# Four moves in one attention kernel: a scaling split between two engines, two subtractions later, and one matrix product moved to the end of each step

**Profiler page.** The page is one execution under the profiler, slowest core; times in us unless marked ns, Lnnn a source line. Parts: engine busy times, 40 slices in busy tenths (PEclk is TensorE's granted clock), DMA queues, the critical chain, the costliest instruction groups (busy, mean ns, idle before and its releaser), DMA issues. The chain is left out here.

```text
span 1051.4 us, 19004 instructions
## 1 busy us (share of the span) xinstructions
PE 1014.1 (96%) x6540; PEld 788.5 (75%) x6540; DVE 689.2 (66%) x1570; ACT 631.6 (60%) x1340; POOL 88.0 (8%) x134
## 2 busy tenths in 40 slices
PE   6889999999999999999999999999999999999995
PEld 2256666666665789988988989888877888888884
DVE  7987878787888897766757657668753442632321
ACT  6987777777777685666556656567732432732421
POOL 0000000000000000000100100101023231331221
PEclk9999999999999999999999999999999999999998
DMA  7772252522412530010000100201115351631111
GB/s 222 257 261 58 62 177 63 168 71 74 142 52 94 183 111 1 31 31 31 18 14 31 31 1 31 81 31 47 51 51 206 121 195 40 214 101 41 36 40 36
DMA packets 62094, 92.15 MB, mean 88 GB/s; under 512 B 24486, under 2 KB 29990, under 8 KB 61990
## 3 DMA queue, kind: packets, MB, share of 16 engines
q1 hardware_dynamic: 56806, 79.32, 22.8%
q0 software_dynamic: 4192, 11.07, 3.2%
q10 hardware_dynamic: 1008, 0.61, 0.2%
HBM read 66.19 MB, written 25.73 MB: 87 GB/s over the span
## 5 line engine op out<-in xcount | busy, mean ns | idle before, releaser
L1009 PE MATMUL score<-dl_xt,dl_weights 128*128 128x384 f32 x1152 | 219.9, 339 | 0.0
L1009 PEld LDWEIGHTS score<-dl_xt,dl_weights 128*128 128x128 f32 x1152 | 202.1, 188 | 8.5 <-issue 3.0
L574 ACT ACTIVATE at_prob<-at_neg,at_negmax 128x576 f32<-128x576 f32 (+1 forms) x160 | 123.6, 773 | 54.1 <-DVE at_negmax L657 40.2
L1169 ACT ACTIVATE dl_val<-score 128x384 f32<-128x384 f32 x96 | 47.1, 490 | 131.1 <-PE score L1009 129.2
L1261 DVE SCALAR_TENSOR_TENSOR dl_sq<-dl_sq,dl_val 128x384 f32<-128x384 f32 x96 | 53.6, 558 | 99.3 <-ACT dl_sq L1171 99.0
L657 DVE CUSTOM_DVE_ANT_0 at_neg<-score,at_bias 128x576 f32<-128x576 f32 (+1 forms) x160 | 114.1, 749 | 2.2 <-PE score L420 1.7
L1816 PE MATMUL o_acc<-dl_weights,ex_ht_hi 128*128 128x512 f32 x336 | 108.9, 405 | 0.8 <-ACT ex_y_sb L1904 0.8
L1786 PE MATMUL score<-dl_weights,ex_xt_hi 128*128 128x512 f32 x336 | 105.7, 396 | 0.0
L435 PE MATMUL o_acc<-at_prob_t,at_v_nat 128*64 128x512 f32 (+1 forms) x320 | 85.7, 616 | 1.2 <-DVE at_o_sb L693 1.2
L428 PEld LDWEIGHTS pt_b<-id_sb,at_prob 128*128 128x128 f32 (+1 forms) x320 | 32.0, 140 | 63.5 <-ACT at_prob L574 48.1
L1479 POOL DMA_INDIRECT slot_dram<-slot_rows,slot_i x18 | 17.8, 989 | 727.1 <-DVE slot_i L1342 723.4
(11 more groups left out here) (222 smaller groups left out, 1987.8 us busy)
## 6 DMA issues: line engine op xcount, KB each, us to landing
dl_raw<-in_moe_w SPq DMA_DIRECT2D x12, 1024.0 KB, 7.0
ex_raw_b<-in_moe_w SPq DMA_DIRECT2D x8, 1024.0 KB, 5.6
at_bias<-bias_dram SPq DMA_DIRECT2D x3, 2304.0 KB, 9.6
bias_dram<-at_prob SPq DMA_DIRECT2D x20, 288.0 KB, 2.1
at_k_all<-in_k SPq DMA_DIRECT2D x16, 288.0 KB, 3.4
at_q_all<-in_q SPq DMA_DIRECT2D x16, 288.0 KB, 4.0
at_v_nat<-in_v SPq DMA_DIRECT2D x16, 288.0 KB, 3.1
bias_dram<-at_rows_sb SPq DMA_DIRECT2D x16, 288.0 KB, 3.7
```

What stands on the lines that cost most here:

```text
L574: nc.scalar.activation(prob[n % 2][0:m, c, :], neg[c][n % 2][0:m, :], ACT.Exp, bias=negmax[c][n % 2][0:m, 0:1], scale=-1.0, accum_out=tota ...
L1009: last = nc.tensor.matmul(h_ps[m % NHB][:, 0:CN], w[f // KT][:, k, fc], x[c % 2][:, k, :], start=k == 0 and n == 0, stop=k == KT - 1 and n ...
```

**Starting point.**

| | before |
|---|---|
| time, median of 3 | 1053.6 us (1052.85 to 1053.79) |
| profiled execution, its own time | 1053.64 us |
| its span in the profile | 1051.4 us |
| TensorE busy, whole span | 1014.1 us (96%) |
| VectorE, ScalarE busy, whole span | 689.2 us (66%), 631.6 us (60%) |
| 0 to 62 us (bias): TensorE, VectorE, ScalarE busy | 45.8, 55.2, 48.7 us |
| 100 to 300 us (attention): TensorE, VectorE, ScalarE busy | 199.5, 159.6, 148.6 us |
| granted TensorE clock in both | 1.00 of full |

**Computes.**

```python
B, H, S, D = 4, 8, 576, 64; hidden = 32
psi_rel = log1p(abs(pos[:, None] - pos[None, :]))
psi_i = log1p(maximum(pos[:, None], 1.0))
h = maximum((psi_rel / psi_i)[..., None] @ w1 + b1, 0)   # S x S x 32
scores = q @ k.T / sqrt(D) + (h @ w2).transpose(2, 0, 1)
scores = scores - max(scores, -1)
attn = exp(scores); attn = attn / (sum(attn, -1) + 1e-9)
x = attn @ v                # then the dense and the routed layer
```

**Patch.** The scaling of `dist_sb` is split: VectorE scales columns 512 to 1147, ScalarE columns 0 to 511, which only sets from the fifth on read. ScalarE also makes `upper`. Of the five low parts of the first pair, VectorE makes three among the features, the fourth behind all features, and the fifth behind the first step's bias additions; TensorE no longer waits for all five ahead of the last set. In attention, the one slot of the values product stands behind all turns of the step, where it stood between those into `pt_a` and those into `pt_b`.

```diff
--- before.py
+++ after.py
@@ -212,7 +212,8 @@
 
         w1_in, b1_in, psi_in, dist_in = sem("w1_in"), sem("b1_in"), sem("psi_in"), sem("dist_in")
         w2_zeroed, w2_rep_in, w2_in, scale_in = sem("w2_zeroed"), sem("w2_rep_in"), sem("w2_in"), sem("scale_in")
-        dist_scaled, b1_negated, bounds_set = sem("dist_scaled"), sem("b1_negated"), sem("bounds_set")
+        dist_scaled, rest_scaled, b1_negated = sem("dist_scaled"), sem("rest_scaled"), sem("b1_negated")
+        lower_set, upper_set = sem("lower_set"), sem("upper_set")
         shift_done, shift_zeroed, shift_read = sem("shift_done"), sem("shift_zeroed"), sem("shift_read")
         table_in = sem("table_in")
         feat_v, feat_a = sem("feat_v"), sem("feat_a")
@@ -255,6 +256,9 @@
             if s < SETS - 2:
                 return [score[s % 2][:, half, 0:HALF] for half in range(2)]
             return [bank[:, 0:HALF] for bank in ((pt_a, pt_b) if s == SETS - 2 else (o_acc, misc))]
+
+        FIRST_SETS = 4
+        REST = DIST0 - (4 * FIRST_SETS - 1) * GQ
 
         def window(s, c):
             return dist_sb[:, DIST0 - (4 * s + c) * GQ:DIST0 - (4 * s + c) * GQ + S]
@@ -395,7 +399,6 @@
                     pe.wait_ge(acc_read, s - 1)
                 if s == SETS - 1:
                     pe.wait_ge(shift_read, 2)
-                    pe.wait_ge(lo_done, NP)
                 for half in range(2):
                     for c in range(4):
                         last = nc.tensor.matmul(acc(s)[half][c * 32:(c + 1) * 32, :], w2_blk[:, :],
@@ -496,10 +499,6 @@
                 for j in range(MID):
                     last = turn_prob(pt_a, j * P, n, j)
                 last.then_inc(pta_done, 1)
-                if t == QT - 1:
-                    values_main(g, 0)
-                elif real(g - 1):
-                    values_main(g - 1, t + 1)
                 pe.wait_ge(prob_done[1], n + 1)
                 if n:
                     pe.wait_ge(ptb_read, n)
@@ -512,6 +511,10 @@
                 if t == QT - 1 and real(g - 1):
                     values_rest(g - 1, misc, REM)
                 turn_prob(misc, 0, n, MID).then_inc(mid_done, 1)
+                if t == QT - 1:
+                    values_main(g, 0)
+                elif real(g - 1):
+                    values_main(g - 1, t + 1)
             for c in range(2):
                 pe.wait_ge(neg_done[c], QT * PAIRS_A)
             misc_free(PAIRS_A, 0)
@@ -577,10 +580,19 @@
 
             act.wait_ge(shift_zeroed, 1)
             nc.scalar.activation(shift[0][:, :], shift[0][:, :], ACT.Relu).then_inc(table_in, 1)
+            act.wait_ge(table_in, 1)
+            act.wait_ge(b1_in, 16)
+            act.wait_ge(psi_in, 16)
+            nc.scalar.activation(upper[:, :], psi_sb[:, :], ACT.Identity, bias=shift[0][:, 0:1], scale=b1c[:, 0:1]).then_inc(upper_set, 1)
+            act.wait_ge(w1_in, 16)
+            act.wait_ge(dist_in, 16)
+            nc.scalar.activation(dist_sb[:, 0:REST], dist_sb[:, 0:REST], ACT.Identity, bias=shift[0][:, 0:1],
+                                 scale=w1c[:, 0:1]).then_inc(rest_scaled, 1)
             act.wait_ge(dist_scaled, 1)
-            act.wait_ge(bounds_set, 2)
+            act.wait_ge(upper_set, 1)
             feature(0)
             feature(1)
+            act.wait_ge(rest_scaled, 1)
             act.wait_ge(shift_done, 1)
             act.wait_ge(table_in, 1)
             nc.scalar.activation(shift[1][:, :], o_acc[:, 0:1], ACT.Identity).then_inc(shift_read, 1)
@@ -707,18 +719,21 @@
             dve.wait_ge(b1_in, 16)
             nc.vector.tensor_scalar(neg_b1[:, :], b1c[:, :], -1.0, None, ALU.mult).then_inc(b1_negated, 1)
             dve.wait_ge(psi_in, 16)
-            nc.vector.tensor_scalar(upper[:, :], psi_sb[:, :], b1c[:, 0:1], None, ALU.mult).then_inc(bounds_set, 1)
             dve.wait_ge(b1_negated, 1)
-            nc.vector.tensor_scalar(lower[:, :], psi_sb[:, :], neg_b1[:, 0:1], None, ALU.mult).then_inc(bounds_set, 1)
+            nc.vector.tensor_scalar(lower[:, :], psi_sb[:, :], neg_b1[:, 0:1], None, ALU.mult).then_inc(lower_set, 1)
             dve.wait_ge(w1_in, 16)
             dve.wait_ge(dist_in, 16)
-            nc.vector.tensor_scalar(dist_sb[:, :], dist_sb[:, :], w1c[:, 0:1], None, ALU.mult).then_inc(dist_scaled, 1)
+            nc.vector.tensor_scalar(dist_sb[:, REST:DISTW], dist_sb[:, REST:DISTW], w1c[:, 0:1], None, ALU.mult).then_inc(dist_scaled, 1)
             dve.wait_ge(dist_scaled, 1)
-            dve.wait_ge(bounds_set, 2)
+            dve.wait_ge(lower_set, 1)
             for s in range(SETS):
+                if s == FIRST_SETS:
+                    dve.wait_ge(rest_scaled, 1)
                 features(s)
-                if s - 4 in EARLY:
+                if s - 4 in EARLY and EARLY[s - 4] < NEEDED[0]:
                     low(0, EARLY[s - 4])
+            for r in range(NEEDED[0], NP - 1):
+                low(0, r)
             for g, t in STEPS:
                 n = g * QT + t
                 m = rows(t)
@@ -726,6 +741,7 @@
                     add_bias(n + 1, 0)
                     add_bias(n + 1, 1)
                 if not real(g):
+                    low(0, NP - 1)
                     continue
                 if t == 0 and g >= 2:
                     dve.wait_ge(rem_done, g - 1)
```

**Forecast.** VectorE was taken as fullest in the bias part, TensorE as nearly always busy in attention. 3 to 4 us from attention plus 0.7 us of the bias part, about 4 us, gave 1049.5 us, range 1041 to 1059 us.

**Outcome.** About level: a run takes 0.16% less time than it did.

| | before | after |
|---|---|---|
| time, median | 1053.82 us (1052.44 to 1056.52) | 1051.72 us (1050.49 to 1053.49) |
| ratio, 95% interval | | 0.9984 (0.9978 to 0.9991) |
| profiled execution's own time, span | 1053.64 us, 1051.4 us | 1051.14 us, 1049.3 us |
| TensorE busy, 0 to 62 and 100 to 300 us | 45.8, 199.5 us | 45.9, 196.4 us |
| ScalarE busy, 100 to 300 us | 148.6 us | 145.1 us |

The kernel became 0.16% faster: a real gain by its interval, and half of the 4 us that were forecast. In the attention stretch TensorE was busy for 199.5 of 200 us and now for 196.4: it has begun to stand idle.

A forecast was written before the change was run, and what follows sets the result against it.

The forecast's parts named there:

- the 4 us that were forecast: Whole kernel: 3 to 4 us from attention plus 0.7 us of the bias part, about 4 us gained.
- the start of the bias part gives nothing: Start of bias part: VectorE's lighter start only lengthens its 0.56 us wait for TensorE to free a feature buffer.
- 0.7 us from the low parts at the end of the bias part: End of bias part: two low parts leave the queue ahead of the last features, attention begins some 0.7 us sooner.
- joined turns save 0.15 us: Attention, TensorE: values interrupting the turns cost about 0.15 us a step, which the new order takes away.
- 80 x 0.15 = 12 us: Attention, by TensorE alone: 0.15 us saved in each of 80 steps, 12 us, not all expected to arrive.
- 0.04 to 0.05 us a step: Attention: gain taken as left after TensorE's bare waits for ScalarE's second exponential, 3 to 4 us in all.
- can lag a few tenths of a microsecond behind the other two engines without harm: Attention: TensorE's lag behind the other two engines does no harm, since VectorE rarely waits for scores.
- The ring named in the forecast: Attention: exponential, turns, values, scores and back to the exponential; now holds the values, about as long as two steps.

**Why the prediction was wrong.**

**What the time came from.** The kernel went from 1053.82 to 1051.72 us, 0.16%, where 4 us were forecast. The main cause is that the values product behind all turns gives nothing in the middle pairs of heads. In the first three of a pair's five steps, a step falls from 3.38, 3.39 and 3.44 us to 3.24, 3.24 and 3.23, together 0.5 us, and in the last two it rises from 3.38 to 3.46 and from 3.92 to 4.34 us, together 0.5 us. There ScalarE's exponential comes too late for the second turns, which the values no longer cover, and in the fifth step the new order itself saves nothing. A pair takes 17.51 us in both kernels. With the product moved only in the first three steps the kernel took 1045.8 us.

**Right: the start of the bias part gives nothing.** The forecast was that VectorE's earlier start would end in a longer wait. It did, 0.81 us against 0.56, and with the change of that start alone the kernel took 1052.9 us beside 1053.5, a difference not clear of noise.

**Right in size: 0.7 us from the low parts at the end of the bias part.** The first turn of attention came 1.02 us sooner, 0.09 us of it from an earlier first product. By itself this move brought only 0.34 us in its trace, so the agreement may owe something to scatter between executions.

**Right for four steps of five: joined turns save 0.15 us.** The first three steps became shorter by 0.14, 0.15 and 0.21 us, and the fourth, once its stall is taken away, by 0.17 us (3.21 against 3.38). The Trainium skill's TensorEngine Tiling (Array Packing), Key Properties, says that changing the tiling mode drains TensorE. In these steps the trace fits this: the turns use the whole array and the values half of its columns, and with the product moved one such change fewer is made. It fits again where the remainder product of the fifth step, which has the mode of the values, was put beside them in their old place: two changes fewer, and the step fell from 3.92 to 3.77 us. But the number of changes does not give the price. In the fifth step the moved values save one change as well, and there the new order is no cheaper. No run shows the drain itself.

**Wrong: that saving in all 80 steps, 80 x 0.15 = 12 us.** This is the step that failed. Of the 12 us the forecast gave 8 to 9 up to waits before the second turns, and so kept 0.04 to 0.05 us a step; for a pair, 0.75 us saved and some 0.5 lost. Measured net from the second pair to the fifteenth: 0.13 us over 70 steps, 0.00 us a step. The loss came out much as allowed. The exponential of head 1 came too late in the two steps that follow the three high parts of a pair's third step, and TensorE stood bare for 0.26 us in step four and at least 0.29 us in step five: when ScalarE's high or VectorE's low parts were cut short, the 0.75 us from the first to the second turns of step four became 0.49, and the 0.61 us of step five 0.32 to 0.36. That the size agrees is partly luck, since no row of the forecast gave it. What fell short is the saving in the fifth step, the one of 64 rows with the remainder product. Where 0.15 us were forecast, its new order costs up to 0.13 us (0.42 us longer in all, less the stall). The last turn takes 0.21 us ahead of the values and 0.01 ahead of the scores, and the short turns have little to give back: before, the values already started 0.33 us after the first of them. Some 0.06 us come back in the step after it, which takes 3.24 us where step five ends with the values and 3.30 where it does not. This one step accounts for most of the distance to the forecast of 1049.5 us: with values and remainder side by side behind its turns, the stall still in it, it took 4.04 us instead of 4.34, and the kernel 1049.9 us.

**Wrong too: TensorE "can lag a few tenths of a microsecond behind the other two engines without harm".** It can in steps one to three, where the second turns start 0.49 us after the first and wait for nothing. In steps four and five it stood still for 0.26 and at least 0.29 us, and nothing behind them made this up.

**Why the average misled.** The forecast read one step and the sum of waits over 300 us and spread both over 80 like steps. The five steps of a pair do not carry like work: the third makes three high and three low parts, the fifth has 64 rows and the remainder product. The weight loader's 42.2 us of waits for the exponential over 52 occasions did tell that the second turns leaned on the cover of the values; it did not tell in which steps the exponential would be early enough without it, and those are the three where the move pays. The trace of before held a sign: counted from a step's first turn, the exponential of head 1 ended after 0.35, 0.69, 0.63, 0.89 and 0.82 us in the five steps, latest in the last two. In the changed kernel it ended 0.61 us after the first turn in step four and 0.46 in step five, and in the first three as a rule no later than 0.15 us after it. The ring named in the forecast was right. It runs through both engines: cutting ScalarE's high parts or VectorE's low parts short removed the stall of step four alike (3.14 and 3.21 us against 3.46). The Trainium skill's TensorE: Matmul & The Clock Gate, Architectural detail, has ScalarE and VectorE work off their queues strictly in order; the trace of the changed kernel agrees, as in a fourth step the scores were done at 209.74 us and the bias addition started at 210.32, behind the low parts and the scaled output.

**Not seen: the end of attention.** From the last pair on to the dense layer's first product the changed kernel takes 21.73 us against 23.12. The first four steps of this pair, which makes no high and low parts for a next one, give 0.55 us. The other 0.84 us come behind them. Before, TensorE waited there 0.63 us ahead of the values and 0.97 us ahead of the turned inverses, both for VectorE's copies; with the values behind all turns it waited 0.50 us for the exponential and 0.30 us for VectorE's scaled output. With the values moved and the bias part left alone the kernel took 1052.5 us beside 1053.4 and had the same end. Without this and the bias part the change would be worth nothing.

**What would have been the better change.** The values last only in steps one to three, and the remainder beside the values in step five, took 1042.5 us, ratio 0.9893 (0.9878 to 0.9908); with the last pair in the full order 1042.1 us, which the times do not tell apart.

**What to carry to other kernels.**

A filler between two dependent pieces of work, here the values between two groups of turns, costs time at its edges and buys cover. Whether to move it is decided step by step: take it out only where the input it covers for is already there, and keep it where the step before is heavier. Read every step of a period before an average is spread over them, and put like products side by side, which here gave 0.15 us in each fifth step with no loss in the others.

**What was not expected of the hardware.**

Putting ScalarE's exponential ahead of the high parts in the third and fourth of the five steps of a pair cost some 30 us. In the profiled execution attention took 35 us longer than in the changed kernel. About 20 us of it are longer waits, 0.4 us in each fourth step and 0.9 in each fifth. The other 15 us are the clock. In one fifth step TensorE stood idle for 0.22 and 0.89 us, its mean granted clock was 0.75 of 2.4 GHz, the values took 1.97 us instead of 1.08 and the step 6.74 us. Fifth steps that kept the full clock took 5.28 us with the same two waits, so these waits alone do not settle when the clock falls. The surplus over 5.28 us adds up to 12 us over seven fifth steps with a mean clock of 0.67 to 0.75, and three first steps of about 4.19 us instead of 3.24, at 0.76 to 0.77, add 3. From 62 to 340 us the mean granted clock was 0.94, while in the changed kernel, where TensorE waits 0.20 us in the fifth step, it stayed at 1.00. That the longer idle time made the clock fall is argued from these rows, not shown by a run of its own.
